# The second MLP's first product as seven block products, with the whole turns of the cosine on GpSimd

**Profile.** One profiled execution on the slowest core, in us unless ns is written; L12 is line 12 of the kernel. 1 busy time (PEld: TensorE's weight loads), 2 busy tenths in 40 slices (PEclk: granted clock), 3 DMA queues, 4 the chain that ended last, 5 costly groups with the idle time before them and its releaser, 6 DMA issues.

```text
span 884.6 us, 15449 instructions
## 1 busy us (share of the span) xinstructions
PE 875.3 (99%) x6105; PEld 818.8 (93%) x6105; DVE 523.9 (59%) x1074; ACT 359.6 (41%) x987; POOL 144.3 (16%) x167
## 2 busy tenths in 40 slices
PE   8999999999999999999999999999999999999998
PEld 6899999999999999999999999999999999999996
DVE  6754555445545523233345986786876876776774
ACT  6653445335434422222223534534433443443433
POOL 6779001001100000000599400000000000000000
PEclk9999999999999999999999999999999999999999
DMA  9981157016701100110333310010000100000001
GB/s 317 340 190 66 60 164 163 9 33 188 162 14 60 50 1 32 41 36 31 124 120 99 115 36 3 35 36 1 37 37 0 37 1 1 36 1 1 36 0 37
DMA packets 25464, 60.86 MB, mean 69 GB/s; under 512 B 2224, under 2 KB 5424, under 8 KB 25392
## 3 DMA queue, kind: packets, MB, share of 16 engines
q1 hardware_dynamic: 22656, 50.70, 16.4%
q0 software_dynamic: 2736, 9.18, 5.7%
HBM read 50.43 MB, written 9.44 MB: 68 GB/s over the span
## 4 chain that ended last, share of the span: by engine, by line
PE 98%; DVE 1%; ACT 0%; issue 0%; POOL 0%; POOLq 0%; ACTq 0%
PE ps L596 46%; PE ps L625 23%; PE ps L644 23%; PE ps L541 1%; PE ps L522 1%; PE ps L499 1%; PE ps L471 1%; PE ps L526 1%; PE ps L493 1%; PE ps L514 0%; PE ps L559 0%; PE ps L563 0%; PE ps L554 0%; DVE ps L866 0%; DVE x L949 0%
## 5 line engine op out<-in xcount | busy, mean ns | idle before, releaser
L596 PE MATMUL ps<-xh,wi_hi 128*128 128x384 f32 x768 | 260.5, 339 | 0.6 <-issue 0.2
L596 PE MATMUL ps<-xh,wi_lo 128*128 128x384 f32 x768 | 258.0, 336 | 0.0
L596 PE MATMUL ps<-xl,wi_hi 128*128 128x384 f32 x768 | 257.3, 335 | 0.0
L596 PEld LDWEIGHTS ps<-xh,wi_hi 128*128 128x128 f32 x768 | 144.2, 188 | 6.7 <-DVE xl L982 0.5
L596 PEld LDWEIGHTS ps<-xl,wi_hi 128*128 128x128 f32 x768 | 144.2, 188 | 4.0
L596 PEld LDWEIGHTS ps<-xh,wi_lo 128*128 128x128 f32 x768 | 144.1, 188 | 0.0
L763 ACT ACTIVATE gh<-rem 128x384 fp32r<-128x384 f32 x96 | 50.5, 526 | 213.3 <-PE ps L644 142.0
L994 DVE TENSOR_TENSOR ps<-ps,fn 128x384 f32<-128x384 f32 x96 | 54.3, 565 | 134.0 <-ACT fn L752 133.9
L625 PE MATMUL ps<-gh,wo_hi 128*128 128x384 f32 x384 | 130.6, 340 | 0.0
L625 PE MATMUL ps<-gl,wo_hi 128*128 128x384 f32 x384 | 128.5, 335 | 0.0
L625 PE MATMUL ps<-gh,wo_lo 128*128 128x384 f32 x384 | 128.4, 334 | 0.0
(11 more groups left out here) (119 smaller groups left out, 1063.3 us busy)
## 6 DMA issues: line engine op xcount, KB each, us to landing
qk<-qkx_in SPq DMA_DIRECT2D x20, 512.0 KB, 5.2
wi_raw<-w_in_in SPq DMA_DIRECT2D x32, 256.0 KB, 4.8
wo_raw<-w_out_in SPq DMA_DIRECT2D x8, 1024.0 KB, 8.7
qkd<-qkf_in POOLq DMA_DIRECT2D x9, 640.0 KB, 7.9
vb<-vx_in SPq DMA_DIRECT2D x20, 256.0 KB, 3.5
y_between<-stage SPq DMA_DIRECT2D x6, 768.0 KB, 4.3
x<-y_between SPq DMA_DIRECT2D x6, 768.0 KB, 4.9
out<-stage SPq DMA_DIRECT2D x18, 256.0 KB, 2.2
```

What stands on the lines that cost most here:

```text
L596: mm = MM(ps[:, h_bank(s), 0:NT], w, xx[:, kc, :], start=(n == 0), stop=(n == last))
```

**Starting point.**

| What | Value |
|---|---|
| Time, median of 3 runs | 887.01 us (886.95 to 887.31) |
| Span of the profiled execution | 884.6 us |
| TensorE busy | 875.3 us (99%), 6105 matmuls |
| VectorE busy | 523.9 us (59%) |
| ScalarE busy | 359.6 us (41%) |
| GpSimd busy | 144.3 us (16%) |
| Chain that ended last, TensorE's share | 98% |
| Device memory, mean | 68 GB/s |

**Task.**

```python
def _moe_ref(x, w_in, w_out):          # first MLP
    h = x @ w_in
    return ((h - np.tanh(h)) @ w_out)

def _moe2_ref(x, w_in, w_out):         # second MLP
    h = x @ w_in
    return ((h * np.cos(h)) @ w_out)

attn_out = _attn_ref(q, k, v)          # 4 batches, 8 heads, 576 positions, 64 channels:
                                       # banded attention plus attention on means of four
x = attn_out.transpose(0, 2, 1, 3).reshape(2304, 512)
x = _moe_ref(x, w_in, w_out)           # w_in 512 x 2048, w_out 2048 x 512, all float32
out = _moe2_ref(x, w2_in, w2_out)      # the same shapes
```

**Modification.** The second MLP takes two token tiles (768 tokens) and two chunks of hidden channels at a time, called a window; there are 3 x 8 = 24. In a window the first product is cut into blocks of 2 x 2 x 2: seven products of sums of blocks (`product`, six matmuls of 384 columns each) stand where eight products of blocks stood. Sums of the weights' blocks are made and split on GpSimd beside the first MLP (`prepare`), stored in device memory (`w2s`), and streamed in 256 KB pieces through a ring of 11 buffers, once for each pair of token tiles. Sums of the tokens' blocks are made on GpSimd (`sums_of_x`), their high parts on ScalarE (`x7_hi`), their low parts on GpSimd (`x7_lo`). The products accumulate in two banks, 6 and 7, from which ScalarE copies and VectorE adds the four blocks of h into SBUF (`copy_of`, `add`). The passes that follow take 768 elements and not 384, and the two that find the whole turns go from VectorE to GpSimd (`turns_of`). The second product (`contract2`) works on 2 x 16 halves of 6 units of three 512-column matmuls; units of the window two before stand between the seven products (`side_upto`), and units of the first MLP's last three steps stand there in the first two windows.

```diff
+GROUPS7 = 7
+HALF = KC // 2
+TURNS = TILES // 2
+NP = FC // 2
+WINDOWS = TURNS * NP
+RINGW = 11
+UNITS2 = 2 * NT // P
+LAST = 3
+SIDE_FIRST = KC * LAST
+def side_upto(k):
+    w, i = k // GROUPS7, k % GROUPS7
+    if w < 2:
+        return SIDE_FIRST // 2 * w + min(i + 1, SIDE_FIRST // 2)
+    late = max(0, w - (WINDOWS - 7))
+    inside = (2, 4, 5, 7, 9, 10, 12) if w < WINDOWS - 7 else (2, 4, 5, 7, 8, 9, 11)
+    return SIDE_FIRST + 2 * UNITS2 * (w - 2) - late + inside[i]
...
 # TensorE
+            def product(k):
+                w, i = k // GROUPS7, k % GROUPS7
+                bank = 7 if i in (1, 3, 5) else 6
...
+                if i == 0:
+                    pe.wait_ge(copied, after(4 * w))
+                elif i == 1:
+                    pe.wait_ge(added, after(3 * w))
+                elif i == 2:
+                    pe.wait_ge(copied, after(4 * w + 1))
+                elif i == 3:
+                    pe.wait_ge(added, after(3 * w + 1))
+                elif i == 4:
+                    pe.wait_ge(copied, after(4 * w + 2))
+                elif i == 5:
+                    pe.wait_ge(copied, after(4 * w + 3))
+                else:
+                    pe.wait_ge(added, after(3 * w + 2))
+                pe.wait_ge(wr_ld[k % RINGW], 16 * (k // RINGW + 1))
...
+                for hl, xx in ((0, x7h[i]), (1, x7h[i]), (0, x7l[i])):
...
+                    for kc in range(HALF):
+                        mm = MM(ps[:, bank, 0:NT], weights[:, hl, kc, :].bitcast(F32R), xx[:, kc, :],
+                                start=(i in (0, 1, 3) and n == 0), stop=(n == 3 * HALF - 1),
...
-            for s in range(STEPS, 2 * STEPS):
-                if s + 3 < 2 * STEPS:
-                    hidden(s + 3)
-                contract(s)
+            for k in range(WINDOWS * GROUPS7):
+                product(k)
+                for n in range(done, side_upto(k)):
+                    beside_products(n)
+                done = side_upto(k)
+            for n in range(done, SIDE_FIRST + UNITS2 * 2 * WINDOWS):
+                beside_products(n)
 # ScalarE, window w
+                if w > 0:
+                    copy_of(w - 1, 3)
+                if w < WINDOWS:
+                    copy_of(w, 0)
...
+                splits = p == NP - 1 and t + 1 < TURNS
+                if splits:
+                    x7_hi(t + 1, 0)
...
+                if w > 0:
+                    sine_of_r(2 * (w - 1))
+                    sine_of_r(2 * (w - 1) + 1)
+                if splits:
+                    x7_hi(t + 1, 1)
+                if w < WINDOWS:
+                    copy_of(w, 1)
+                if splits:
+                    x7_hi(t + 1, 2)
+                if w > 0:
+                    g2_hi(2 * (w - 1))
+                    g2_hi(2 * (w - 1) + 1)
+                if w < WINDOWS:
+                    copy_of(w, 2)
 # VectorE, window w
+                if w > 0:
+                    remainder(2 * (w - 1))
+                if w < WINDOWS:
+                    add(w, 0)
+                if w > 0:
+                    remainder(2 * (w - 1) + 1)
+                if w > 0:
+                    for e in (2 * (w - 1), 2 * (w - 1) + 1):
+                        g2(e)
+                    for e in (2 * (w - 1), 2 * (w - 1) + 1):
+                        g2_lo(e)
+                if w < WINDOWS:
+                    add(w, 1)
...
+                if w < WINDOWS:
+                    add(w, 2)
 # GpSimd
+            def turns_of(e):
+                h = hidden_of(e)
+                gp.wait_ge(added, after(3 * (e // 2) + (3 if e % 2 == 0 else 2)))
+                if e % 2:
+                    gp.wait_ge(copied, after(4 * (e // 2) + 4))
+                gp.wait_ge(r_done, after(e))
+                nc.gpsimd.tensor_scalar(turn[:, :], h[:, :], 1.0 / TWO_PI, MAGIC, ALU.mult, ALU.add).then_inc(u_done, 1)
+                gp.wait_ge(u_done, after(e + 1))
+                nc.gpsimd.tensor_scalar(turn[:, :], turn[:, :], 1.0, -MAGIC, ALU.mult, ALU.add).then_inc(n_done, 1)
...
+            def x7_lo(t, i):
+                gp.wait_ge(x7h_done, after(GROUPS7 * t + i + 1))
+                TT(x7l[i][:, :, :], block_of(i), x7h[i][:, :, :].bitcast(F32), ALU.subtract).then_inc(x7l_done, 1)
...
+            for w in range(1, WINDOWS + 1):
+                t, p = w // NP, w % NP
+                turns_of(2 * (w - 1))
+                turns_of(2 * (w - 1) + 1)
+                if w == 2:
+                    split_wo(1, WG - 1)
+                if t + 1 < TURNS and p == 4:
+                    sums_of_x(t + 1)
+                if t + 1 < TURNS and p == NP - 1:
+                    for i in range(4):
+                        x7_lo(t + 1, i)
+                if t and p == 0 and w < WINDOWS:
+                    for i in range(4, GROUPS7):
+                        x7_lo(t, i)
```

More of the change, by code:

```diff
@@ L415, in _ @@
                 more = u in LBUF and later_local(u) is not None
+                prepared = PREP_AT.get(u)
+                if prepared is not None and prepared > 0:
+                    store_prep(prepared - 1)
                 if more:
@@ L431, in _ @@
                         load_first_values(b + 1)
-            while next_store < 4:
+                if prepared is not None:
+                    load_prep(prepared)
+            store_prep(PREPS - 1)
+            while next_store < 5:
                 store_y(next_store)
                 next_store += 1
-            load_x2(0)
[L436 to L461, removed]
+            sp.wait_ge(prep_stored, 32 * PREPS)
@@ new lines, in _ @@
+            first = STEPS - FC
+            sp.wait_ge(o_done, after(o_last(first + 3)))
+            load_wo(1, 0, w2_out)
+            sp.wait_ge(h_done, after(first + 8))
+            load_x2(0)
+            for k in range(4):
+                load_wr(k)
+            sp.wait_ge(o_done, after(o_last(first + 7)))
+            load_wo(1, 1, w2_out)
+            sp.wait_ge(h_done, after(first + 12))
+            for k in range(4, RINGW):
+                load_wr(k)
+            sp.wait_ge(o_done, after(o_last(first + 11)))
@@ new lines, in _ @@
+            load_wo(1, 2, w2_out)
+            for k in range(RINGW, WINDOWS * GROUPS7):
+                w, i = (k - RINGW) // GROUPS7, (k - RINGW) % GROUPS7
+                if w == 2 and i == 0:
+                    sp.wait_ge(o_done, after(o_last(STEPS - 1)))
+                    load_wo(1, 3, w2_out)
+                    store_y(TILES - 1)
+                if w % NP == 3 and i == 0 and w // NP + 1 < TURNS:
+                    load_x2(w // NP + 1)
+                if w % NP == 2 and w > NP and i < UNITS2:
+                    store_out(w // NP - 1, i)
+                load_wr(k)
@@ L462, in _ @@
+            for j in range(UNITS2):
+                store_out(TURNS - 1, j)
             sp.wait_ge(y_stored, 16 * TILES)
-            sp.wait_ge(stored, 48 * TILES)
+            for i in range(3):
+                sp.wait_ge(stored[i], 16 * UNITS2 // 3 * TURNS)
         @block.tensor
@@ L591, in hidden @@
                         pe.wait_ge(wi_split, after(kc + 1))
-                    elif t % TILES == 0 and c % 4 == 0:
-                        pe.wait_ge(wi_split, after(16 * m + c + kc + 1))
+                    elif t == 0 and c % 4 == 0:
+                        pe.wait_ge(wi_split, after(c + kc + 1))
                     hi, lo = (w[:, (c // 4) * KC + kc, (c % 4) * P:(c % 4 + 1) * P] for w in (wi_hi, wi_lo))
@@ L599, in hidden, with contract @@
                     mm.then_inc(h_done, 1)
-            def contract(s):
-                m, t, c = s // STEPS, s // FC, s % FC
+            def contract(s, parts=range(KC)):
+                t, c = s // FC, s % FC
                 first, last = c == 0, c == FC - 1
-                if t % TILES == 0:
-                    if m == 0 and c in (2, 3):
+                if t == 0:
+                    if c in (2, 3):
                         pe.wait_ge(wo_split_v, after(c - 1))
                     else:
-                        pe.wait_ge(wo_split, after(16 * m + c + 1 - (2 if s > 3 else 0)))
-                pe.wait_ge(gh_done, after(s + 1))
+                        pe.wait_ge(wo_split, after(c + 1 - (2 if s > 3 else 0)))
+                if parts[0] == 0:
+                    pe.wait_ge(gh_done, after(s + 1))
@@ new lines, in contract @@
+                for j in parts:
+                    if s == 0 and j == 0:
+                        pe.wait_ge(gathered, after(FIRST))
+                    if first and t and j < 2:
+                        pe.wait_ge(ev_act, after(2 * (t - 1) + j + 1))
+                    if first and t and j >= 2:
+                        pe.wait_ge(ev_dve, after(2 * (t - 1) + j - 1))
+                    cols = slice(j * P, (j + 1) * P)
+                    for n, (w, gg) in enumerate(((hi, g_hi), (lo, g_hi), (hi, g_lo))):
+                        if j == 0 and n == 2:
+                            pe.wait_ge(gl_done, after(s + 1))
```

(148 more changed lines are left out.)

313 lines of the change are left out of this document (155 added, 158 removed).

**Forecast.** The prediction took TensorE to bound the second MLP, busy 100.00 of 100 us at full clock. Products saved, -25.2 us, plus 12.5 us of costs gave -12.7 us, near 874 us, with a range of 864 to 886.

**After the run.** New time over old: 1.060, so slower.

The changed kernel takes 940.45 us (936.43 to 944.34) where the kernel before takes 887.16 us: a ratio of 1.060 (1.056 to 1.063), 53 us slower. The profiled execution has a span of 934.6 us, against 884.6.

The account below looks back on a forecast made before the run.

Parts of the forecast that it names:

- the 25.2 us saved: Second MLP, TensorE: of 1152 narrow products 1008 stay, so 144 of 0.175 us each, 25.2 us in all, leave TensorE.
- The round of the small engines: Second MLP, once a window: the loop through GpSimd, VectorE and ScalarE takes about 14.7 us against TensorE's 15.7, so steady windows hold.
- the fourth block's copy: ScalarE, queued behind the sine: it comes 11.7 us after the sixth product, where TensorE arrives after 12.2.
- the feared way to a slower kernel: GpSimd's passes at 768 elements take 1.5 us: 22 windows lose 1.2 us each, about 889 us; chance of slower 0.15.
- The two changes of token tile: Second MLP, at each change: ScalarE's extra splits stand in the small engines' loop and cost about 2 us each.
- The output's end: End of the output: a cost of about 1 us.
- The start: Second window of the second MLP: with only six narrow side units, TensorE would wait about 4.5 us.
- 3 spread: Small waits, no place named: perhaps 3 us in all.

**Why the prediction was wrong.**

The forecast was 874 us, in a range of 864 to 886, and the kernel took 940.45. The main cause is that what the change added beside the products (the preparation of the weights' sums in GpSimd's and SyncE's queues, GpSimd's sums and low parts of the tokens, the output through three buffers, weight splits ahead of the first turns) held TensorE back for 75.1 us in the profile, 72.9 of them in four places, where the products saved are worth 25.2. It is shown by the run with those four taken out: no preparation beside attention and fourteen of sixteen left out, GpSimd's sums and low parts of the later tokens cut to one column, six output buffers, and the splits behind the turns. It took 874.08 us, against 940.45 with the four and 886.63 for the kernel before.

- **What bounds the kernel, and the 25.2 us saved.** The prediction took TensorE for the limit and a saved product at 0.175 us a matmul. That held: windows with nothing beside them take 15.68 to 15.69 us, against the 15.67 that the sum gives.
- **The round of the small engines just fits a window.** It said that the loop through GpSimd, VectorE and ScalarE takes 14.7 us against 15.7 of TensorE's work, with 0.5 us to spare at the fourth block's copy. That held too: in an undisturbed window the copy ended 11.3 us after the sixth product and TensorE came 0.7 us later. GpSimd's pass at 768 elements took 0.84 us and not the 1.07 estimated, so the feared way to a slower kernel, 1.5 us a pass, was not what happened.
- **"The two changes of token tile, about 2 us each."** This step failed. They cost 20.4 us, in six windows. The prediction saw ScalarE's extra splits and not GpSimd's. While GpSimd subtracts or adds with both operands in SBUF, VectorE's passes with both operands in SBUF mostly take 2.5 to 2.6 us, not 0.96, whereas its sums with one operand in PSUM stay at 0.54 to 0.56. The Trainium skill, SBUF — State Buffer, section Who interferes with whom, says that a VectorE instruction with two SBUF inputs contends with a GpSimd instruction that reads SBUF, and that one with at most one, outside VectorE's two-port modes, does not; the trace agrees in both. The kernel before showed it already: its VectorE pass of 0.55 us took 1.64 beside a weight split of GpSimd. The round had 0.7 us to spare, so one stretched pass was enough. With GpSimd's passes cut to one column, and ScalarE's splits kept, the six windows lost 0.6 us and the kernel took 923.27 us; that run takes away GpSimd's own time as well as the clash, so how much each is worth stays open.
- **The first MLP was left out of the sum.** This step failed too, and is the largest miss. The prediction gave it nothing, and it costs 24.0 us in the profile (24 to 31 in those of kernels with the same first MLP). Two things act there. SyncE's queue is in order, and the store of each prepared sum waits for GpSimd, ahead of the next load of queries and keys; with the stores behind the loads the kernel took 927.23 us. And the preparations move some 19 MB beside attention in rows of 512 bytes; with a sixteenth of those bytes it took 927.56. Either way some 15 us of the delay stayed; with no preparation beside attention 0.5 us did. How the rest divides between order, bytes and GpSimd's time was not shown.
- **The output's end, about 1 us.** This failed: the end itself was about right (the last window is 1.0 us shorter with the four losses out), but the two earlier outputs cost 14.5 us. VectorE's last copy waited 4.05 us for one of three buffers, ahead of the remainders in an engine that works in order. With six buffers the kernel took 928.00 us, and the two windows fell from 22.85 to 15.71 and from 22.41 to 16.89; the second keeps 1.9 us, as the output's last unit stands later there.
- **The start, 4.5 us.** Its place was right and its size was not: it cost 14.0. The second window took 23.15 us, as 8 us of weight splits stood ahead of the first turns in GpSimd's queue; with the splits behind the turns it took 16.46. But 3.5 us came back in two later windows and the times, 938.37 and 940.45, cannot be told apart. With all four taken out, 7.4 us of the start were left.
- **The granted clock.** Nothing was counted for it. At eight of TensorE's waits, of 2.42 to 10.72 us, it fell to 1.2 GHz for some microseconds, and at one of 2.92 us it did not; its mean is 0.980 over the span against 1.000 before. The same 5961 matmuls kept TensorE busy for 869.1 us in the changed kernel and for 854.5 with the four losses out, so an estimate of this cost is 14.6 us. It is inside the figures above.

The sum of 874 us is thus that of the kernel without these four losses. That it agrees with the measured 874.08 is partly chance: of the 12.7 us of small costs that are left there (25.2 less the 12.55 gained) 7.4 are the start and 4.1 the two windows behind it, whereas the forecast had 12.5 us with 4.5 at the start, 4 at the changes of tokens (0.6 measured with the passes cut), 1 at the output and 3 spread.

**What to carry to other kernels.**

When work is moved to an idle engine, count three things beside its busy time: what stands behind it in that engine's and in the transfer queue's order, how many passes of the other engine with two SBUF operands run beside its own, and how much slack the loop has (here 0.7 us of 15.7, so the disturbances went through to TensorE). Look at every phase in which the new work runs, not only at the one it serves: a third of the lost time (24.0 of 75.1 us) was in the first MLP, in code that the saving never touched. A loss of many small waits is found by the lengths of equal windows: those that are longer name the guilty statement.

**What the runs showed of the hardware.**

- VectorE with two operands in SBUF (128 x 768, float32): 0.96 us alone, mostly 2.5 to 2.6 us beside GpSimd's two-operand passes, and 1.4 to 2.05 us in the others that were stretched. Both sides were stretched: GpSimd's pass went from 1.85 to 2.57 us, and its 512-element scalar pass from 0.62 to 1.33.
- GpSimd's scalar pass over 768 elements (float32 to float32) took 0.84 us, where 512 (float32 to fp32r) took 0.62 with VectorE idle: somewhat less than in proportion. The 0.71 read from the kernel before was a mean of 0.62 and of passes of 0.72 to 0.93 beside VectorE's.
- TensorE's granted clock fell to half (1.2 GHz) at eight single waits of 2.42 to 10.72 us in stretches otherwise full of work, and not at one of 2.92: a mean of 0.50 from 246 to 256 us, and the product that followed a wait of 3.68 us took 1.65 us for four matmuls, not 0.86.
- The time scattered with the four losses in (936.43 to 944.34) and not without them (873.95 to 874.49).
